# Front jobs of an attention and two-MLP kernel: scores four jobs ahead, bias rows on two partitions

## What was changed

Four banks of PSUM instead of two hold front scores, and the loops of all engines are turned so that scores run four jobs ahead of the transposes, maxima and exponentials three, reciprocals and normalising two. The two bias rows lie on partitions 64 and 65 instead of 64 and 96, so that the contraction has 66 rows and not 97; their constant parts are written with fewer memsets, their transfers all go through SyncE's queue, and ahead of them stand the loads of the first four jobs' columns, not those of all eight. The epsilon is added on VectorE, not on ScalarE. The other work is placed one piece to a turn, the first ordinary job's masks and exponentials are within the loops, and the front's second buffer of `soft` lies at its end.

```diff
-FRONT_LEAD = 2
-BELOW = 32
+FRONT_GROUPS = (0, 2, 4, FRONT)
+SCORE_BANKS = (0, 1, 5, 6)
+BIASED = DH + 2
-W1_FRONT = {4: 0, 5: 1, 7: 2}
+W1_FRONT = {3: 0, 6: 1, 7: 2}
...
         def f_score(j, i):
-            return bank[:, j % 2, f_cols(i)]
+            return bank[:, SCORE_BANKS[j % 4], f_cols(i)]
         def f_soft(j):
-            at = 3 * P * (j // 2 % 2)
+            at = (TRI - 3 * P) * (j // 2 % 2)
...
@@ sync
-            load_front_qk(0, FRONT_LEAD)
+            def load_front_bias(g, lo, hi):
+                sp.dma_start(f_qk[DH + 1:BIASED, lo:hi, 0:SPLIT], cum_s[lo:hi, 0:SPLIT]).then_inc(f_bias_loaded[g], 16)
+                sp.dma_start(f_qk[DH:DH + 1, lo:hi, SPLIT:], cum_s[lo:hi, 0:SPLIT]).then_inc(f_bias_loaded[g], 16)
+            load_front_qk(0)
+            load_front_qk(1)
+            sp.wait_ge(cum_ready, 1)
+            sp.wait_ge(f_rows, 2)
+            load_front_bias(0, 0, 2)
+            sp.wait_ge(f_rows, 3)
+            sp.wait_ge(f_less, 1)
+            load_front_bias(1, 2, FRONT)
             load_front_v(0, 1)
-            load_front_qk(FRONT_LEAD, FRONT)
-            sp.wait_ge(cum_ready, 1)
-            sp.dma_start(f_qk[96:97, 0:FRONT_LEAD, 0:SPLIT], cum_s[0:FRONT_LEAD, 0:SPLIT]).then_inc(f_bias_loaded[0], 16)
...
+            load_front_qk(2)
             load_front_v(1, FRONT // 2)
@@ gpsimd
-            front_rows(0, FRONT_LEAD)
-            pool.wait_ge(f_rows, 2)
+            nc.gpsimd.memset(f_qk[DH:BIASED, 0:2, 0:SPLIT], 1.0).then_inc(f_rows, 1)
+            nc.gpsimd.memset(f_qk[DH:BIASED, 0:2, SPLIT:], -1.0).then_inc(f_rows, 1)
+            nc.gpsimd.memset(f_qk[DH:BIASED, 2:FRONT, 0:SPLIT], 1.0).then_inc(f_rows, 1)
+            pool.wait_ge(f_rows, 3)
...
-            front_rows(FRONT_LEAD, FRONT)
-            pool.wait_ge(f_rows, 4)
...
+            for b in range(2):
+                clear_tail(b, OFF[-1], TRI - 3 * P)
+            front_normalise(0)
+            front_normalise(1)
             for j in range(FRONT):
-                front_normalise(j)
-                if j < 2:
-                    nc.gpsimd.memset(soft[j][:, OFF[-1]:TRI], 0.0).then_inc(tail_zero, 1)
-                if j == 3:
+                if j + 2 < FRONT:
+                    front_normalise(j + 2)
+                if j == 1:
                     upper(0)
-                if j == 6:
+                if j == 4:
                     upper(1)
@@ scalar
-            act.wait_ge(f_rows, 2)
-            act.wait_ge(cum_ready, 1)
-            act.dma_start(f_qk[DH:DH + 1, 0:FRONT_LEAD, SPLIT:], cum_s[0:FRONT_LEAD, 0:SPLIT]
-                          ).then_inc(f_bias_loaded[0], 16)
...
+            for j in range(3):
+                front_exp(j)
             for j in range(FRONT):
+                if j in (1, 3, 5):
+                    front_copy(j)
+                if j + 3 < FRONT:
+                    front_exp(j + 3)
+                else:
+                    exp(0, j + 3 - FRONT)
+                if j == 1:
+                    lower(0)
+                if j == 4:
+                    lower(1)
+                if j in (2, 4, 6):
+                    front_x_hi(j // 2 - 1)
+                if j in (2, 5, 6):
+                    w1_hi_copy({2: 0, 5: 1, 6: 2}[j])
@@ vector
-            front_less(0, FRONT_LEAD)
-            clear_st(0)
+            nc.vector.memset(f_qk[DH:BIASED, 2:FRONT, SPLIT:], -1.0).then_inc(f_less, 1)
             dve.wait_ge(s_loaded, 16)
             cum_part(0)
-            front_less(FRONT_LEAD, FRONT)
             dve.wait_ge(cum_ready, 1)
             cum_part(1)
+            clear_st(0)
...
             def front_reciprocal(j):
+                dve.wait_ge(f_exp_done, 2 * j + 2)
+                nc.vector.tensor_scalar(f_eps[:, own], f_sums[:, own], EPS, None, ALU.add).then_inc(f_eps_done, 1)
...
+            front_neg(0)
+            front_neg(1)
+            front_reciprocal(0)
+            cum_lo()
+            front_neg(2)
+            front_reciprocal(1)
             for j in range(FRONT):
+                if j % 2 == 0 or j == FRONT - 1:
+                    front_copy(j)
+                if j + 3 < FRONT:
+                    front_neg(j + 3)
+                else:
+                    neg_scores(0, j + 3 - FRONT)
+                if j + 2 < FRONT:
+                    front_reciprocal(j + 2)
+                if j in (3, 5, 7):
+                    front_x_lo((j - 3) // 2)
+                if j == 1:
+                    clear_st(1)
+                if j == 2:
+                    split_q(0)
+                if j == 3:
+                    split_k(0)
+                if j == 4:
+                    w1_lo_sub(0)
+                if j == 5:
+                    split_q(1)
+                    split_k(1)
+                if j == 6:
+                    w1_lo_sub(1)
@@ tensor
             def front_scores(j):
+                if j in FRONT_GROUPS:
+                    pe.wait_ge(f_qk_loaded[FRONT_GROUPS.index(j)], 16)
+                if j in (0, 2):
+                    pe.wait_ge(f_bias_loaded[j // 2], 32)
+                need(pe, f_neg_done, 2 * (j - 3))
-                    ins = nc.tensor.matmul(f_score(j, i), f_qk[0:97, j, P * i:P * (i + 1)],
+                    ins = nc.tensor.matmul(f_score(j, i), f_qk[0:BIASED, j, P * i:P * (i + 1)],
...
-            front_scores(0)
-            front_scores(1)
+            for j in range(4):
+                front_scores(j)
             for j in range(FRONT):
-                if j + 2 < FRONT:
-                    front_scores(j + 2)
-                else:
-                    scores(0, j + 2 - FRONT)
-                if j >= 2:
-                    front_output(j - 2)
                 front_transposes(j)
+                if j >= 1:
+                    front_output(j - 1)
+                if j + 4 < FRONT:
+                    front_scores(j + 4)
+                elif j < FRONT - 1:
+                    scores(0, j + 4 - FRONT)
```

More of the change, by code:

```diff
@@ L310, in program @@
         s_loaded = sem("s_loaded")
-        f_qk_loaded = [sem(f"f_qk_loaded{g}") for g in range(2)]
+        f_qk_loaded = [sem(f"f_qk_loaded{g}") for g in range(3)]
         f_bias_loaded = [sem(f"f_bias_loaded{g}") for g in range(2)]
@@ L396, in f_out @@
             return bank[:, 3 + pair % 2, 0:SPLIT]
-        def f_group(j):
-            return 0 if j < FRONT_LEAD else 1
         def width1(c):
@@ L475, in load_bias, with load_front_qk @@
                 sp.dma_start(st[0:4, 3, 0:keys(x)].bitcast(F32), src[:, 2:6, 0:keys(x)]).then_inc(bias_loaded[x % 2], 16)
-            def load_front_qk(lo, hi):
-                sp.dma_start(f_qk[0:DH, lo:hi, :], front_qk[:, lo:hi, :]).then_inc(f_qk_loaded[f_group(lo)], 16)
+            def load_front_qk(g):
+                lo, hi = FRONT_GROUPS[g:g + 2]
+                sp.dma_start(f_qk[0:DH, lo:hi, :], front_qk[:, lo:hi, :]).then_inc(f_qk_loaded[g], 16)
             def load_front_v(lo, hi):
                 sp.dma_start(f_v[:, lo:hi, :, :, :], front_v[:, lo:hi, :, :, :]).then_inc(f_v_loaded[min(lo, 1)], 16)
-            load_front_qk(0, FRONT_LEAD)
-            load_front_v(0, 1)
-            load_front_qk(FRONT_LEAD, FRONT)
-            sp.wait_ge(cum_ready, 1)
-            sp.dma_start(f_qk[96:97, 0:FRONT_LEAD, 0:SPLIT], cum_s[0:FRONT_LEAD, 0:SPLIT]).then_inc(f_bias_loaded[0], 16)
[L488 to L492, removed]
+            def load_front_bias(g, lo, hi):
[9 more added lines that the diff above has]
+            load_front_bias(1, 2, FRONT)
+            load_front_v(0, 1)
+            load_front_qk(2)
             load_front_v(1, FRONT // 2)
@@ L592, in _ @@
             nc.gpsimd.memset(ones, 1.0).then_inc(ones_ready, 1)
-            def front_rows(lo, hi):
-                nc.gpsimd.memset(f_qk[DH:DH + BELOW, lo:hi, 0:SPLIT], 1.0).then_inc(f_rows, 1)
-                nc.gpsimd.memset(f_qk[DH:DH + BELOW, lo:hi, SPLIT:], 0.0).then_inc(f_rows, 1)
             pool.wait_ge(ones_ready, 1)
-            front_rows(0, FRONT_LEAD)
-            pool.wait_ge(f_rows, 2)
+            nc.gpsimd.memset(f_qk[DH:BIASED, 0:2, 0:SPLIT], 1.0).then_inc(f_rows, 1)
+            nc.gpsimd.memset(f_qk[DH:BIASED, 0:2, SPLIT:], -1.0).then_inc(f_rows, 1)
+            nc.gpsimd.memset(f_qk[DH:BIASED, 2:FRONT, 0:SPLIT], 1.0).then_inc(f_rows, 1)
+            pool.wait_ge(f_rows, 3)
             nc.gpsimd.memset(causal[:, :], 0.0).then_inc(causal_ready, 1)
@@ L667, in front_normalise, with clear_tail @@
                                             ).then_inc(f_prob_done, 1)
+            def clear_tail(b, lo, hi):
+                nc.gpsimd.memset(soft[b][:, lo:hi], 0.0).then_inc(tail_zero, 1)
+            for b in range(2):
+                clear_tail(b, OFF[-1], TRI - 3 * P)
+            front_normalise(0)
+            front_normalise(1)
             for j in range(FRONT):
-                front_normalise(j)
-                if j < 2:
-                    nc.gpsimd.memset(soft[j][:, OFF[-1]:TRI], 0.0).then_inc(tail_zero, 1)
```

(82 more changed lines are left out.)

## The computation

```python
def _attn_ref(q, k, v, s):            # (4, 8, 576, 64), s: (4, 8, 576)
    scores = scale * np.matmul(q, k.transpose(0, 1, 3, 2))
    cum = np.cumsum(np.maximum(s, 0.0), axis=-1)
    bias = -(cum[:, :, :, None] - cum[:, :, None, :])
    scores = np.where(causal, -1000000000.0, scores + np.minimum(bias, 0.0))
    scores = scores - np.max(scores, axis=-1, keepdims=True)
    attn = np.exp(scores)
    attn = attn / (np.sum(attn, axis=-1, keepdims=True) + 1e-09)
    return np.matmul(attn, v)
x = attn_out.transpose(0, 2, 1, 3).reshape(2304, 512)
x = np.maximum(np.maximum(x @ w1, x @ w2), x @ w3) @ w_out     # 512 -> 768 -> 512
x = ((x @ w_a) * (x @ w_b)) @ moe2_w_out                       # 512 -> 1536 -> 512
```

## Where the time went without the edit

| | |
|---|---|
| median of 3 runs | 932.98 us (932.75 to 933.5) |
| profiled execution, its time | 932.2 us |
| profiled execution, its span | 930.4 us |
| TensorE busy over the span | 901.0 us (97%) |
| VectorE, ScalarE, GpSimd busy | 600.1 us (64%), 478.1 us (51%), 364.6 us (39%) |
| TensorE's waits up to 50 us | 9.6 us once for bias rows, 7.8 us in six waits for GpSimd's normalising, 3.0 us in two for VectorE's maxima |
| first matmul of the dense products | 39.16 us |

### One profiled run, no edit

One profiled execution on the slowest core, in us unless ns is written; L12 is line 12 of the kernel. 1 busy time (PEld: TensorE's weight loads), 2 busy tenths in 40 slices (PEclk: granted clock), 3 DMA queues, 4 the chain that ended last, 5 costly groups with the idle time before them and its releaser, 6 DMA issues.

```text
span 930.4 us, 16766 instructions
## 1 busy us (share of the span) xinstructions
PE 901.0 (97%) x5992; PEld 889.2 (96%) x5992; DVE 600.1 (64%) x1266; ACT 478.1 (51%) x1084; POOL 364.6 (39%) x463
## 2 busy tenths in 40 slices
PE   5699999999999999999999999999999999999998
PEld 4599899999999999999999999999999999999998
DVE  6688678766665667563335777775676775776750
ACT  4678777776655666543223554442443442444420
POOL 6699776665453544521012233322233231224200
PEclk9999999999999999999999999999999999999999
DMA  8353332232222211100032333221232121121101
GB/s 267 124 179 108 95 95 71 72 96 60 67 66 60 70 60 60 40 2 29 1 125 60 108 122 102 69 79 61 79 95 63 46 69 60 54 69 46 46 1 68
DMA packets 29249, 70.85 MB, mean 76 GB/s; under 512 B 3360, under 2 KB 14672, under 8 KB 29072
## 3 DMA queue, kind: packets, MB, share of 16 engines
q1 hardware_dynamic: 29164, 69.78, 23.8%
q10 hardware_dynamic: 4, 0.00, 0.0%
HBM read 59.88 MB, written 9.88 MB: 75 GB/s over the span
## 4 chain that ended last, share of the span: by engine, by line
PE 93%; DVE 3%; issue 1%; ACT 1%; POOL 1%; DMA 1%; DVEq 0%; POOLq 0%; ACTq 0%
PE bank L1664 27%; PE bank L1503 25%; PE bank L1671 16%; PE bank L1523 8%; PE bank L1456 6%; PE bank L1470 5%; PE bank L1484 5%; DMA f_qk<-x_raw 1%; DVE w_lo_even L1161 0%; ACT soft L789 0%; PE bank L1556 0%; PE bank L1577 0%; DVE soft L1115 0%; POOL soft L666 0%; DVE w_lo L1095 0%
## 5 line engine op out<-in xcount | busy, mean ns | idle before, releaser
L1503 PE MATMUL bank<-xs_hi,w_hi 128*128 128x256 f32 (+1 forms) x576 | 174.7, 303 | 1.0 <-ACT h_raw L773 0.7
L1503 PE MATMUL bank<-xs_hi,w_lo 128*128 128x256 f32 (+1 forms) x576 | 170.7, 296 | 0.0
L1503 PE MATMUL bank<-xs_lo,w_hi 128*128 128x256 f32 (+1 forms) x576 | 170.6, 296 | 0.0
L643 POOL TENSOR_SCALAR soft<-soft,rden 128x384 f32<-128x384 f32 (+4 forms) x144 | 90.4, 646 | 117.0 <-DVE rden L1101 103.9
L1503 PEld LDWEIGHTS bank<-xs_hi,w_hi 128*128 128x128 f32 x576 | 109.2, 190 | 2.1 <-issue 1.3
L1503 PEld LDWEIGHTS bank<-xs_lo,w_hi 128*128 128x128 f32 x576 | 109.4, 190 | 0.8
L1503 PEld LDWEIGHTS bank<-xs_hi,w_lo 128*128 128x128 f32 x576 | 109.3, 190 | 0.0
L1115 DVE CUSTOM_DVE_ANT_0 soft<-bank,causal 128x384 f32<-128x384 f32 (+4 forms) x144 | 79.4, 560 | 37.8 <-PE bank L1456 36.7
L1124 DVE TENSOR_TENSOR pt_lo<-bank,pt_hi 128x384 fp32r<-128x384 f32 (+4 forms) x144 | 71.2, 503 | 49.5 <-ACT pt_hi L741 48.0
L729 ACT ACTIVATE soft<-soft,neg_max 128x384 f32<-128x384 f32 (+4 forms) x144 | 88.9, 618 | 22.9 <-DVE neg_max L1115 21.8
L1671 PE MATMUL bank<-g_hi,wd_lo 128*128 128x384 f32 x288 | 96.2, 334 | 0.0
(11 more groups left out here) (147 smaller groups left out, 2263.5 us busy)
## 6 DMA issues: line engine op xcount, KB each, us to landing
qk_raw<-in_qk SPq DMA_DIRECT2D x32, 576.0 KB, 3.9
raw_even<-in_w SPq DMA_DIRECT2D x18, 512.0 KB, 3.7
raw_odd<-in_w SPq DMA_DIRECT2D x17, 512.0 KB, 3.5
w_raw<-in_w SPq DMA_DIRECT2D x16, 384.0 KB, 5.3
v_raw<-in_v SPq DMA_DIRECT2D x32, 160.0 KB, 2.2
y_raw<-y_dram SPq DMA_DIRECT2D x3, 1536.0 KB, 8.7
outT<-o_stage SPq DMA_DIRECT2D x24, 192.0 KB, 1.9
raw_even<-in_w SPq DMA_DIRECT2D x6, 256.0 KB, 3.6
```

The lines of the kernel that those rows point to most:

```text
L643: nc.gpsimd.tensor_scalar(part, part, rden[n % 2][:, i:i + 1], 1.0, ALU.mult, ALU.mult).then_inc(prob_done, 1)
L1503: ins = nc.tensor.matmul(up_ps[g][:, 0:width1(c)], up1_w(w, f, g, kc), x[:, kc, 0:width1(c)], start=(kc == 0 and at == 0), stop=(kc == KC ...
```

## A guess before measuring

The stretch before the first dense product, at 39.16 us, was taken as the bound, with TensorE nearly full after it. Start -2.5, turns -4.5 and given back +0.5 sum to -6.5 us: 926.5 us, range 923.5 to 930.0.

## Measured

Faster: a run takes 0.57% less time than it did.

The changed kernel takes 928.34 us (median of 4 runs, 926.98 to 928.73), the kernel before on the same chip 933.24 us (932.75 to 933.77): 4.9 us less, a ratio of 0.9943 with a 95% interval of 0.9931 to 0.9955. The forecast was 926.5 us with a range of 923.5 to 930.0.

A forecast was written before the change was run, and what follows sets the result against it.

The forecast's parts named there:

- What bounds the kernel: Start to first dense product, at 39.16 us: TensorE is nearly full afterwards, so savings before it reach the end almost whole.
- The start: First scores, waiting until 9.62 us for bias rows: with 512 KB ahead, rows land near 7 us, -2.5 us.
- The turns: Late front turns of 3.3 us, a chain through four engines: about 2.5 us each, on five or six, -4.5 us.
- Slack and banks: Front loops: scores four jobs ahead give the chain slack, so a turn can approach 2.35 us, say 2.5.
- Given back: Turn 4 may wait for bias rows through DRAM; last output still passes ScalarE and VectorE before dense work: +0.5 us.
- The other side: Late transfers stall all engines; idle cut returns in first dense slots behind GpSimd: about 935 us; chance of slower 0.04.

## Afterwards

### Why the prediction was right, and where its sum was off

The kernel was forecast at 926.5 us from 932.98, and took 928.34 us beside 933.24: 4.9 us of the forecast 6.5. **The main cause of the gain is an earlier first dense product, 34.78 instead of 39.16 us in the profile**, with 891.5 us from there to the end against 891.2 us before. Two parts of the change bring it, and each alone is worth about as much. Bias rows queued early in the kernel before made it 3.05 us faster (930.05 against 933.1 us), though its scores then started at 6.00 us, earlier than the 7.09 us of the change. The change with its bias rows late again, that is, the new loops and all that goes with them, was 3.1 us faster than the kernel before (930.01 against 933.1 us). Together they gave 4.9 us; that this is less than their sum of 6.1 us is within the uncertainty of the times, but the trace shows an overlap, below.

A turn is the distance in TensorE's timeline from the transposes of one front job to those of the next; turn 1 is from job 0 to job 1, turn 7 from job 6 to job 7.

- **What bounds the kernel.** I took all savings before the first dense product to reach the end almost whole. That held in the main: it comes 4.38 us earlier, the span is 4.1 us shorter, and the median time is 4.9 us less. What was lost behind it stands in the last point.
- **The start, -2.5 us.** The bias rows were expected near 7 us instead of 9.62 us, because less would be loaded ahead of them. TensorE's first scores came at 7.09 us (-2.53), and at 9.65 us when 1.28 MB of column and value loads were put ahead of the rows again. The reason held too, but it is the bytes and not the queue: sent through ScalarE's own queue behind the same loads, the rows let the scores start only at 10.17 us. The Trainium skill says in "DMA: Bandwidth & Descriptors", section "Issuing engines are not separate DMA queues", that transfers of all issuing engines run on the same 16 DMA engines and interleave. The runs agree, with 10.17 us. What I missed is what the early rows cost. SyncE waited for VectorE's sums until 4.55 us and then took until 7.50 us to issue four small transfers of rows, 0.60 to 0.74 us each. So from 5 to 8 us the transfer engines moved 3 GB/s instead of 221, and the columns of jobs 4 to 7 landed at 14.0 us. That made turn 1 3.10 us; with the rows queued late it was 1.98 us. The rows of jobs 2 to 7 issued behind those columns were not tried in the new loops. At the scores for which TensorE idles near 30 us only 0.98 of the 2.56 us was left, and by the medians 1.7 us at the end.
- **The turns, -4.5 us.** This is the term that was mis-sized. I read turns of 3.3 us as a chain through four engines and expected 2.5 us with slack, for five or six of them. Turns 4 to 6 went from 9.80 to 5.59 us together, -4.21 us, even below 2.35 us each. But I let the whole front shrink with them. The seven turns as a whole took 18.98 us instead of 19.32 us. Turn 1, short before (1.38 us), grew by 1.72 us, 1.1 us of it by the loads just named. Turn 2 was TensorE's own work and not a chain: without idle time it took 3.20 us (3.13 us before), where the same work took 1.64 us in turn 4 at the full rate. Turn 7 grew by 1.79 us, and the trace puts that to VectorE's order: two splits for ordinary job 1 (0.61 and 0.75 us) and a copy stand ahead of the mask of job 0's second tile, TensorE stands idle 1.79 us for it, and the last transposes stand behind the scores that wait. With the splits behind the mask that wait was 0.23 us and the last transposes came 2.03 us earlier, 0.49 us of it by a higher clock. The kernel then took 927.01 us, no less than the 926.98 us of the changed kernel's one run without a stretch at the lower clock, so the time does not show what the order alone is worth.
- **Slack and banks.** I gave the scores four jobs ahead as what makes the slack. With scores in two banks, so that a job's scores wait for the masks of two jobs before, the time was 928.37 us, the same. The gain of the loops is not in the banks. It must lie in what else they change (exponentials three jobs ahead of the transposes, normalising two, one other piece to a turn); which of these does it was not tried apart.
- **Given back, +0.5 us.** TensorE waited 0.66 us for the bias rows that go through DRAM, as expected; that wait lies between the transposes of jobs 4 and 5. What followed the last transposes took 3.45 us instead of 4.49 us, since the first masks and exponentials of the ordinary jobs are in the loops now. That gain of 1.04 us, and the 0.47 us before the first transposes, were not in my sum. The lower clock took a part again: from the scores for which TensorE idles near 30 us to the first dense product it was 4.58 us, and 3.55 us in the run with the rows on ScalarE's queue, which did the same work at the full rate.
- **The other side.** I named as the strongest danger that idle cut from the front comes back in the first dense slots, behind a nearly full GpSimd. A small part did. In the first 20 us from the first dense product on TensorE was busy 16.2 us, 17.7 us before the change, with waits of 0.76 us for GpSimd and 1.07 us for VectorE. The equal remainders of 891.5 and 891.2 us hide it, as the kernel before has a stretch at the lower clock in its own (0.57 from 44 to 48 us). Profiles with none behind the first dense product compare better: the remainder was 890.3 and 890.7 us in the two where the first dense product came at 37.0 us, and 891.5 to 891.6 us in the three where it came at 33.4 to 35.3 us. So I estimate that about 1 us of what is saved at the front comes back there, and not all of it as in that rival.

In sum: -2.53 for the start, -0.34 for the turns instead of -4.5, and -1.51 at both ends of the loops instead of +0.5.

### What to carry to other kernels

A loop turned so that stages run ahead shrinks only the turns that were a chain; write down every turn, for the ones that wait for a load or stand behind another piece in one engine's order give the gain back. Before a small urgent transfer is queued early, look at what its issuing engine must wait for and how long the issuing itself takes (here 0.60 to 0.74 us for each of four): loads behind it start late, and a second queue does not help while the transfer engines are full (scores at 10.17 us). A mask or copy that another engine waits for goes ahead of the preparation of later jobs in the same turn; here that cut TensorE's wait from 1.79 to 0.23 us, though the time at a like clock did not show it. And two remainders that are equal in length are compared only after a look at the clock in each.

### What the runs showed of the hardware

- A granted clock of 1.00 in the record is no proof of full rate in the first 20 us. In the changed kernel four matmuls of one shape took 1.49 us at 17.37 us and 0.82 us at 20.15 us, with 1.00 recorded in both windows. In the run where TensorE had work from 1.1 us on, the scores at 7.33 us were fast (eight in 1.55 us), and after an idle stretch of 2.53 us that ended at 14.46 us the record did show 0.51 from 15 to 20 us, with matmuls as long as in the changed kernel. The Trainium skill warns in "TensorE: Matmul & The Clock Gate", section "Seeing it yourself", that records of this gate have been seen to be unreliable on this chip; these rows agree, so durations of one shape are the better witness.
- Short stretches at the lower of the two levels (1.2 instead of 2.4 GHz) lie in different places in kernels that differ little: 0.57 from 44 to 48 us before the change, 0.50 from 30 to 32 us after it. In the changed kernel the four matmuls that end TensorE's idle 1.79 us took 1.33 us; in the run with the rows on ScalarE's queue they ended an idle 1.78 us too, and took 0.80 us. So the idle time alone does not decide it. The changed kernel's one run with 1.000 over its span was 1.1 to 1.8 us shorter than its other three. In the kernel before it made no such difference: of nine runs beside the first variants the one at 1.000 took 932.88 us, their median was 933.1, and the fastest, 932.25 us, had 0.994. No run isolated this, but in the changed kernel it is as large as the differences between some of the variants.
